# Attention and two gated MLPs on one core: where two heads' running sums come from, and the order of squares and first weights at the end of the prologue

### What is the reference?

```python
s_pos = np.maximum(s, 0.0)
cum = np.cumsum(s_pos, axis=-1)
bias = -(cum[:, :, :, None] - cum[:, :, None, :])
scores = np.where(causal, -1000000000.0, scale * (q @ k.T) + np.minimum(bias, 0.0))
attn = softmax(scores) @ v            # per head
x = attn.transpose(0, 2, 1, 3).reshape(B * S, H * D)
# first MLP
rms = np.sqrt(np.mean(x * x, axis=-1, keepdims=True) + 1e-06)
xn = x / rms * rms_g
x = (silu(xn @ w_gate) * (xn @ w_val)) @ w_out
# second MLP, without the norm
out = (silu(x @ w2_gate) * (x @ w2_val)) @ w2_out
```

### What does the change do?

Five things. The sums of pair 0 for the keys of the four full tiles (`cum_bc[0]`) are read back from the scratch, right behind the store, ahead of the loads of pair 1's q and k; the two matmuls and the two copies that spread them are gone, and those that spread `cum_tail` use banks 0 and 1. `W0` goes from 16 items ahead of the last `SQ` of the prologue to right behind it. The last `SQ` of the first batch is made by GpSimd for tokens 384 to 575 only; the squares of tokens 0 to 383 (the first block) are made by VectorE behind its copy of the last `PV0`, and the first `R` adds them with a second matmul. The root's table is loaded on ScalarE by a small activation ahead of the wait for the sum of squares, for every `R` with b == 0. The waits of `Q`, `S` and `M` on the removed copies go or count less.

```diff
@@ -245,7 +245,7 @@
     order, rest = att[:first], att[first:]
 
     order.insert(30, ("LW", 0, 0, 0))
-    order.insert(len(order) - 16, ("W0", 0, 0, 0))
+    order.append(("W0", 0, 0, 0))
     for x in itertools.chain(*prep_order(0)):
         order += rest[:2]
         rest = rest[2:]
@@ -413,7 +413,7 @@
         ones = sb(ctx, "ones", [P, P])
         g_col = sb(ctx, "g_col", [P, KT])
         eps_col = sb(ctx, "eps_col", [P, 1])
-        table_col = sb(ctx, "table_col", [P, 1])
+        table_col = sb(ctx, "table_col", [P, 2 * len(BLOCK_HALVES)])
         psum = ctx.enter_context(nc.psum_tensor("psum", [P, 8, 512], FP32))
 
         one = ExitStack()
@@ -514,6 +514,7 @@
         act_taken = sem("act_taken")
         sq_made = sem("sq_made")
         sq_added = sem("sq_added")
+        sq_first = sem("sq_first")
         ss_ready = sem("ss_ready")
         rms_done = sem("rms_done")
         rinv_done = sem("rinv_done")
@@ -574,8 +575,7 @@
 
 
 
-        spread_copies = [(cum_tail[:, FULL * P:S], psum[:, 2, 0:TAIL]), (cum_tail[:, 0:FULL * P], psum[:, 3, 0:FULL * P])]
-        spread_copies += [(cum_bc[0][:, hh, 0:FULL * P], psum[:, hh, 0:FULL * P]) for hh in range(2)]
+        spread_copies = [(cum_tail[:, FULL * P:S], psum[:, 0, 0:TAIL]), (cum_tail[:, 0:FULL * P], psum[:, 1, 0:FULL * P])]
 
 
         def pt_tile(pt, hh, i):
@@ -850,11 +850,12 @@
             load_rows(sp, 0, kf, k_raw)
             sp.wait_ge(cum_made, 1)
             sp.dma_start(cum_dram, cum).then_inc(cum_stored, 16)
+            sp.wait_ge(cum_stored, 16)
+            load_cum(0)
             load_rows(sp, 1, qf, q_raw)
             load_rows(sp, 1, kf, k_raw)
             sp.wait_ge(zeroed, 2)
             load_v(0)
-            sp.wait_ge(cum_stored, 16)
             load_cum(1)
             load_v(1)
             for kind, a, b, c in order:
@@ -943,10 +944,8 @@
                         x = cum_tail[:, FULL * P:S]
                         nc.gpsimd.tensor_tensor(x, x, mask_t[:, :], ALU.add).then_inc(mask_done, 1)
                     else:
-                        if b == FULL - 1 and a:
-                            pool.wait_ge(cum_loaded[a % 2], (a // 2 + a % 2) * 32)
-                        elif b == FULL - 1:
-                            pool.wait_ge(cum_copied, 4)
+                        if b == FULL - 1:
+                            pool.wait_ge(cum_loaded[a % 2], (a // 2 + 1) * 32)
                         else:
                             pool.wait_ge(z_done, 2 * unit(a, b))
                         apart(pool)
@@ -977,11 +976,16 @@
                             apart(pool)
                         nc.gpsimd.tensor_tensor(dst, src, src, ALU.mult).then_inc(sq_added, 1)
                     else:
-                        nc.gpsimd.tensor_tensor(sq[:, :], src, src, ALU.mult).then_inc(sq_made, 1)
+
+                        c0 = W if a == BATCH_PAIRS - 1 else 0
+                        if a == BATCH_PAIRS + 1:
+                            pool.wait_ge(ss_ready, 1)
+                            apart(pool)
+                        nc.gpsimd.tensor_tensor(sq[:, c0:S], src[:, c0:S], src[:, c0:S], ALU.mult).then_inc(sq_made, 1)
                         pool.wait_ge(sq_made, bb * (BATCH_PAIRS - 1) + tile)
                         pool.wait_ge(sq_added, a)
                         apart(pool)
-                        nc.gpsimd.tensor_tensor(dst, dst, sq[:, :], ALU.add).then_inc(sq_added, 1)
+                        nc.gpsimd.tensor_tensor(dst[:, c0:S], dst[:, c0:S], sq[:, c0:S], ALU.add).then_inc(sq_added, 1)
                 elif kind == "W0":
                     gv_lo(0)
                 elif kind == "G" and c == 0:
@@ -1092,6 +1096,12 @@
                     apart(dve)
                     dst = x_t[:, tile, batch_col(bb) + tok:batch_col(bb) + tok + toks]
                     nc.vector.tensor_copy(dst, psum[:, ring_bank[n], 0:toks]).then_inc(ring_done, 1)
+                    if (kind, a) == ("PV0", BATCH_PAIRS - 1):
+                        ring_taken(dve, n)
+                        dve.wait_ge(sq_added, a)
+                        apart(dve)
+                        x = x_t[:, tile, 0:W]
+                        nc.vector.tensor_tensor(sq[:, 0:W], x, x, ALU.mult).then_inc(sq_first, 1)
                 elif kind == "Q":
                     n = ring_use[kind, a, b, c]
                     copies = qkt_copies(a, b, ring_bank[n])
@@ -1374,16 +1384,20 @@
                                              accum_out=den[slot][:, hh:hh + 1]).then_inc(exp_done, 1)
                 elif kind == "R":
                     r = rms0[a] + b
+                    if r == 0:
+                        act.wait_ge(const_made, 3)
+
+                    if b == 0:
+                        nc.scalar.activation(table_col[:, 2 * a:2 * a + 1], eps_col[:, :], ACT.Sqrt)
                     act.wait_ge(ss_ready, r + 1)
                     if r == 0:
-                        act.wait_ge(const_made, 3)
                         apart(act)
                     x = tok_cols(sq_sum, a, b)
                     nc.scalar.activation(x, halved(psum[:, rms_bank(a, b), 0:W], a, b), ACT.Sqrt, bias=eps_col[:, :], scale=1.0 / DM
                                          ).then_inc(rms_done, 1)
                 elif kind == "RV" and b == BLOCK_HALVES[a] - 1:
 
-                    nc.scalar.activation(table_col[:, :], eps_col[:, :], ACT.Tanh)
+                    nc.scalar.activation(table_col[:, 2 * a + 1:2 * a + 2], eps_col[:, :], ACT.Tanh)
                 elif kind == "R2":
                     act.wait_ge(ring_ready, ring_use[kind, a, b, c] + 1)
                     nc.scalar.activation(tok_cols(sq_sum, a, b), psum[:, ring_bank[ring_use[kind, a, b, c]], 0:W], ACT.Sqrt,
@@ -1527,11 +1541,11 @@
             pe.wait_ge(const_made, 4)
             pe.wait_ge(cum_made, 1)
             for n, (dst, src) in enumerate(spread_copies):
-                keys = (slice(FULL * P, S), slice(0, FULL * P))[min(n, 1)]
-
-                for hh, part in ((0, slice(0, TAIL)), (1, slice(TAIL, P))) if n < 2 else ((n - 2, slice(0, P)),):
+                keys = (slice(FULL * P, S), slice(0, FULL * P))[n]
+
+                for hh, part in ((0, slice(0, TAIL)), (1, slice(TAIL, P))):
                     base = ident[0:HEADS, hh:hh + 1]
-                    pick = bass.AP(base.tensor, base.offset, [base.ap[0], [0, part.stop - part.start]])
+                    pick = bass.AP(base.tensor, base.offset, [base.ap[0], [0, TAIL]])
                     mm = nc.tensor.matmul(src[part, :], pick, cum[:, keys], start=True, stop=True)
                 mm.then_inc(cum_spread, 1)
 
@@ -1556,8 +1570,6 @@
                 if kind == "Q":
                     if b == 0:
                         pe.wait_ge(qk_loaded[a % 2], (a // 2 + 1) * 128)
-                    if (a, b) == (0, 2):
-                        pe.wait_ge(cum_copied, 1)
                     apart(pe)
                     if b < 2:
                         src = (q_raw, k_raw)[b][a % 2]
@@ -1578,7 +1590,7 @@
                     if n == 0:
                         pe.wait_ge(zeroed, 6)
                     elif n == 1:
-                        pe.wait_ge(cum_copied, 4)
+                        pe.wait_ge(cum_copied, 2)
                     elif n == PLAIN * TILES:
                         pe.wait_ge(zeroed, 15)
                     apart(pe)
@@ -1644,7 +1656,11 @@
                     nc.tensor.matmul(psum[:, bank, 0:W], ones[:, :], tok_cols(sq_sum, a, b), start=True, stop=True).then_inc(ring_ready, 1)
                 elif kind == "R":
                     last = ((BLOCK_FIRST[a] + b + 1) * W - 1) // S
-                    pe.wait_ge(sq_added, (last + 1) * BATCH_PAIRS)
+                    if a == 0:
+                        pe.wait_ge(sq_added, BATCH_PAIRS - 1)
+                        pe.wait_ge(sq_first, 1)
+                    else:
+                        pe.wait_ge(sq_added, (last + 1) * BATCH_PAIRS)
                     bank = rms_bank(a, b)
                     if a == 0:
                         ring_taken(pe, ring_held[bank])
@@ -1657,8 +1673,10 @@
                         ph = a * MLPS - 1
                         pe.wait_ge(u_done, q0[ph] + FT * halves(ph))
                     apart(pe)
-                    nc.tensor.matmul(halved(psum[:, bank, 0:W], a, b), ones[:, :], tok_cols(sq_sum, a, b), start=True, stop=True
-                                     ).then_inc(ss_ready, 1)
+                    mm = nc.tensor.matmul(halved(psum[:, bank, 0:W], a, b), ones[:, :], tok_cols(sq_sum, a, b), start=True, stop=a > 0)
+                    if a == 0:
+                        mm = nc.tensor.matmul(psum[:, bank, 0:W], ones[:, :], sq[:, 0:W], start=False, stop=True)
+                    mm.then_inc(ss_ready, 1)
                 elif kind in "GgUu":
                     n, g = a * FT + b, kind in "Uu"
                     bank, x_sp, w_sp = gate_bank(a, b, c) + g, xs1, gv_sp[(a * FT + b) % GV_RING]
```

### Where does the old version spend its time?

The page is one execution under the profiler, slowest core; times in us unless marked ns, Lnnn a source line. Parts: engine busy times, 40 slices in busy tenths (PEclk is TensorE's granted clock), DMA queues, the critical chain, the costliest instruction groups (busy, mean ns, idle before and its releaser), DMA issues.

```text
span 1105.2 us, 19198 instructions
## 1 busy us (share of the span) xinstructions
PE 1068.8 (97%) x6152; PEld 955.9 (86%) x6152; DVE 695.6 (63%) x1341; ACT 612.8 (55%) x1314; POOL 690.3 (62%) x748
## 2 busy tenths in 40 slices
PE   7988999999999999988899999999999999999998
PEld 3656998997788888877799999999779999999986
DVE  5665742455355536868498745888877875488742
ACT  3776563655466657655365544555555655356532
POOL 2674576656566865755488682786836869268731
PEclk9988999999999999999999999999999999999999
DMA  5753554444554553412422231123321223112211
GB/s 137 182 138 90 147 147 127 109 126 128 155 135 126 138 152 90 117 59 93 126 59 77 77 96 39 58 65 90 95 96 39 77 79 96 56 40 77 77 39 58
DMA packets 183619, 108.07 MB, mean 98 GB/s; under 512 B 64800, under 2 KB 163104, under 8 KB 183520
## 3 DMA queue, kind: packets, MB, share of 16 engines
q1 hardware_dynamic: 182304, 106.55, 34.2%
q10 hardware_dynamic: 1216, 0.30, 0.1%
HBM read 102.02 MB, written 4.79 MB: 97 GB/s over the span
## 4 chain that ended last, share of the span: by engine, by line
PE 82%; DVE 8%; issue 3%; POOL 3%; ACT 2%; DMA 1%; DVEq 0%; SPq 0%; POOLq 0%; ACTq 0%
PE psum L1717 30%; PE psum L1547 21%; PE psum L1677 19%; PE psum L1620 3%; PE psum L1638 3%; PE psum L1600 2%; DVE x_t L1195 1%; DVE u_sp L1052 1%; PE psum L1565 1%; PE psum L1628 1%; DVE probs L1120 1%; PE psum L1589 1%; DVE sq_sum L1134 1%; PE psum L1606 1%; DVE b_sp L1060 1%
## 5 line engine op out<-in xcount | busy, mean ns | idle before, releaser
L1717 PE MATMUL psum<-b_sp,a_sp 128*128 128x384 f32 x2016 | 353.0, 335 | 2.6 <-ACT p L1463 1.2
L1717 PEld LDWEIGHTS psum<-b_sp,a_sp 128*128 128x128 f32 x2016 | 348.9, 188 | 6.4 <-issue 3.5
L1677 PE MATMUL psum<-xs,gv_sp 128*128 128x384 f32 x1152 | 236.2, 348 | 0.0
L1677 PEld LDWEIGHTS psum<-xs,gv_sp 128*128 128x128 f32 x1152 | 195.7, 189 | 10.1 <-issue 6.3
L932 POOL TENSOR_TENSOR wo_sp<-raw,wo_sp 128x512 fp32r<-128x512 f32 x86 | 116.9, 1361 | 106.7 <-ACT wo_sp L1322 106.6
L925 POOL TENSOR_TENSOR gv_sp<-raw,gv_sp 128x1024 fp32r<-128x1024 f32 x48 | 116.1, 2419 | 76.1 <-ACT gv_sp L1315 76.0
L1547 PE MATMUL psum<-wo_sp,u_sp 128*128 128x512 f32 x648 | 155.5, 398 | 7.8 <-DVE wo_sp L1177 6.1
L1547 PE MATMUL psum<-u_sp,wo_sp 128*128 128x384 f32 x864 | 161.1, 342 | 0.3 <-POOL wo_sp L932 0.3
L1547 PEld LDWEIGHTS psum<-wo_sp,u_sp 128*128 128x128 f32 x648 | 120.7, 188 | 40.2 <-issue 10.8
L1547 PEld LDWEIGHTS psum<-u_sp,wo_sp 128*128 128x128 f32 x864 | 150.4, 188 | 3.2 <-issue 2.5
L1052 DVE TENSOR_TENSOR u_sp<-u_raw,u_sp 128x384 fp32r<-128x384 f32 (+1 forms) x96 | 109.0, 1135 | 63.3 <-ACT u_sp L1332 62.5
(11 more groups left out here) (121 smaller groups left out, 1470.4 us busy)
## 6 DMA issues: line engine op xcount, KB each, us to landing
raw<-in_moe_w_gate SPq DMA_DIRECT2D x96, 256.0 KB, 3.1
raw<-in_moe_w_val SPq DMA_DIRECT2D x96, 256.0 KB, 3.4
raw<-in_moe_w_out SPq DMA_DIRECT2D x96, 256.0 KB, 3.0
cum_bc<-cum_scratch SPq DMA_DIRECT2D x30, 256.0 KB, 4.1
cum_tail<-cum_scratch SPq DMA_DIRECT2D x30, 144.0 KB, 3.7
k_raw<-in_k SPq DMA_DIRECT2D x32, 128.0 KB, 2.4
v_f<-in_v SPq DMA_DIRECT2D x32, 128.0 KB, 2.7
q_raw<-in_q SPq DMA_DIRECT2D x30, 128.0 KB, 2.8
```

What stands on the lines that cost most here:

```text
L1677: mm = nc.tensor.matmul(psum[:, bank, 0:W], w_sp[:, w, int(g), kt, :], x_sp[:, x, kt, c * W:(c + 1) * W], start=kt == 0 and (w, x) == PASS ...
L1717: mm = nc.tensor.matmul(psum[:, bank, 0:W], a_sp[n % GV_RING][:, w, A_PLACE[a_name], kt, :], b_sp[:, B_PLACE[b_name], x, kt, :], start=fre ...
```

### How long did it take before?

| what | value |
|---|---|
| three timed runs | 1107.1, 1107.9, 1107.91 us; median 1107.9 |
| the profiled execution's own time | 1106.99 us |
| its span | 1105.2 us |
| PE busy | 1068.8 us, 97% of the span |
| DVE, POOL, ACT busy | 695.6, 690.3, 612.8 us |
| PE's share of the chain that ended last | 82% |
| granted TensorE clock, mean | 0.992 of full speed |

### Faster or slower?

The edit hardly moved the run time (-0.16%).

The kernel with the change takes 1106.16 us (median of 13 runs, 1104.87 to 1107.47), the kernel before in the same comparison 1107.71 us (13 runs, 1106.34 to 1109.53). The ratio is 0.9984, 95% interval [0.9977, 0.9992]: 1.6 us or 0.16% less, where 4.8 us were forecast (1102.9 us against 1107.71).

What follows compares the result with a forecast made beforehand. TensorE was taken as full from about 95 us, with GpSimd the limit at the prologue's end; 0 + 2 + 1.5 + 1 + 0.5 = 5 us gave 1102.9 us, 8 in 10 between 1099.5 and 1107.0.

Steps and rivals of the forecast that it cites:

- TensorE full from about 95 us, so the first 95 us decide: Whole kernel: TensorE is full from about 95 us, so only time taken off before then pays, and it stays off.
- TensorE's head start of 3.7 us: Start: two spreading matmuls go, 1024 of some 1600 columns, so first transposes and scores move up about 3.7 us.
- The load queue falls behind and pair 1's tail sums hold VectorE until about 29 us: Start: queue waits for the store and issues two more broadcasts, about 3 us; late tail sums hold VectorE until about 29.
- So the start nets 0, or 1 us of loss: Start: most of the 3.7 us is lost again, the start may end 1 us late; counted as 0.
- The split of the first weights behind the squares: 2 us, plus 0.5 us of clock: Prologue's end: 2.37 us GpSimd split leaves TensorE's path, 2 us counted; shorter idling may keep the clock up, 0.5 us.
- The squares by VectorE: 1.5 us: Prologue's end: first root waits for a shorter VectorE square, not GpSimd's 1.40 us add; 1.5 us net of second matmul.
- The table load ahead of the wait: 1 us: Prologue's end: the root's table load of 1.28 us goes ahead of its wait, gaining 1 us.
- The end as a whole: 5 us: Prologue's end: split, squares and table load together 4.5 us, plus 0.5 us if shorter idling keeps the clock up.

### Why was the prediction right in direction and wrong in size?

The forecast was a gain of 5 us on 1107.9 us, which is 4.8 us against the kernel before as timed beside the change: 0 from the start (pair 0's sums read back from memory and not spread by TensorE) and 5 from the prologue's end (the weights' split behind the squares, the first block's squares on VectorE, the early table load). Measured were 1.6 us. With the start's part alone the kernel took 1109.25 us, 2.0 us more than the kernel before beside it (1107.23, ratio 1.0018, interval 1.0007 to 1.0029); with the end's part alone 1104.07 us, 3.2 us less (ratio 0.9971, interval 0.996 to 0.9982). The main cause of the small gain is therefore this: reading two heads' sums back from memory makes the kernel 2 us slower where nothing was counted, and that eats more than half of what the prologue's end gives. The rest of the miss is the end, 3.2 us where 5 were counted.

- **TensorE full from about 95 us, so the first 95 us decide.** Right: from 95.3 us on TensorE is busy for 990.6 us before and 989.5 us after, and the first gate matmul moved from 95.09 to 94.07 us.
- **TensorE's head start of 3.7 us.** Right: pair 1's first scores start at 22.10 us and not 25.70.
- **The load queue falls behind and pair 1's tail sums hold VectorE until about 29 us.** Right: 28.47 us, from 27.20. The queue issued them 2.5 us later (23.91, from 21.39), where 3 were estimated.
- **So the start nets 0, or 1 us of loss.** This step failed; it measured 2.0 us of loss. It stopped at the first wait. The next pair's tail sums come through the same queue, behind six loads of weights. Before, GpSimd already waited 2.52 us for them, until 39.63 us; after, their load was issued at 35.59 us instead of 31.08 and GpSimd had them at 41.54 us, 1.9 us later, so VectorE got to pair 2 at 42.07 instead of 40.16. A head start ahead of a wait for the queue is worth nothing, while what lands later counts in full. While VectorE waited for pair 1's sums, TensorE stood still for 3.79 us, and then the granted clock was 0.50 from 30 to 32 us: four matmuls of 64x384 took 1.65 us, 0.92 before. By the trace this cost nothing more, as VectorE still waited 2.93 us at pair 2. Issuing pair 1's tail sums before pair 2's rows shows how the wait moves: VectorE started pair 1 at 23.70 us, 4.8 us earlier than in the change, then GpSimd waited 7.95 us for pair 2's tail sums, and the time was 1107.92 us. With the weight loads moved back as well the kernel took 1104.60 us, about the time of the end's part alone. The weights moved alone brought nothing (1107.90 us): pair 1's tail sums stayed late (29.02 us), and GpSimd waited 1.47 us for pair 4's.
- **The split of the first weights behind the squares: 2 us, plus 0.5 us of clock.** The two together measured 3.5 us; the mechanism holds, but it is not the whole of it, and the clock was under-sized. Before, GpSimd worked from the start of its part of the split (73.59 us, 2.37 us long) to the end of its add (81.65) with gaps of only some 0.2 us, so the split did delay the sum of squares, as forecast. The same item also stood in the way on ScalarE: TensorE's wait behind pair 4's last scores (64x128), 2.08 us, ends on VectorE, which had waited for a ScalarE copy behind ScalarE's part of the split (72.06 us, 1.05 us long). With the end's part alone that wait is 1.14 us, 0.94 less. The stretch of work behind it, up to the sum of squares, has no wait of note in either: it took 5.90 us at a granted clock of 0.50 (1.2 GHz) before and 3.34 us at 1.00 (2.4 GHz) with the end's part alone. Those 2.56 us are the clock, where 0.5 was counted; they could be had only with GpSimd free as well, which before was busy until 81.65 (an estimate from those rows, not a run). In the profiled execution of the full change the wait was 1.13 us and the clock fell nevertheless: it was at 1.2 GHz from 77 to 80 us, eight transposes took 1.97 us and not 1.42, and the stretch took 4.62 us, so 1.3 us of the 3.5 were missing. That the shorter wait is what keeps the clock up is argued, not shown: of the six profiled executions with the end's part the clock stayed up through this stretch in three and fell in three; in the two without it (the kernel before, and the start's part alone) it fell in both.
- **The squares by VectorE: 1.5 us.** Over-sized, it is about 0.6: from the end of the transposes ahead of it to the end of the sum of squares 1.85 us before, 1.29 after. Before, TensorE waited only 0.97 us for GpSimd's add of 1.40 us, and the second matmul costs 0.65 us from start to start.
- **The table load ahead of the wait: 1 us.** Wrong, it is at most 0.3. ScalarE walks the same list, and the high part of the weights' split (1.04 us), put just ahead of it by the same change, and a copy of 0.47 us held it back. In the change it started 0.41 us before the sum of squares was done; with the end's part alone 0.32 us after, as in the one run without the early load. From the end of the sum to the start of VectorE's reciprocal it took 2.05 us before, 1.92 in the change, 2.32 with the end's part alone and 2.24 in the run without the early load.
- **The end as a whole: 5 us.** By the traces 4.2 us where the clock held (22.80 us from pair 4's last scores to the gate before, 18.56 with the end alone) and 2.9 us in the profiled execution of the change (19.88); by the times 3.2 us. Of the 4.2 us, 2.56 are the clock's.

The Trainium skill, "ScalarE: Activation LUTs", section "What ACT_TABLE_LOAD costs", gives 1283 ns for a load, and every load here took 1.28 us. It adds a drain of some 1380 ns for a switch; in the kernel before the sum was done at 82.67 us, the load ran from 82.81 to 84.09 and the root began at 84.11; in the change a copy ended at 81.36 and the load began at 81.38. So no such drain stood beside this load, and the measurement decides.

Open: eight profiled executions do not say how often the clock falls in the prologue's end, or why; the times of the change spread over 2.6 us, those of the kernel before over 3.2. The three pieces of the end were not timed apart, so their sizes are read from traces. It was not tried whether the new order of loads helps the kernel before, nor whether issuing the tail sums from another engine's queue would let the head start through.

### What carries over to other kernels?

Before trading compute for a load, follow the queue that will carry the load: list what is issued behind it until the queue next runs dry, and look in the trace for every consumer that waits for that queue already; what lands later there counts in full (1.9 us here), and a head start ahead of such a wait counts nothing. An operation "put ahead of the wait" only helps if its engine is free by then, so read what stands in front of it in that engine's own order, including what the same change has put there. Where an item has a part on more than one engine, follow each: the weights' split was forecast to matter on GpSimd, and TensorE's longest wait there came from its part on ScalarE. Two halves of a change can have opposite signs; time each alone.

### What did the runs show of the hardware?

- Most single issues of a load took the queue 0.4 to 0.6 us, but with many loads in flight some issues took 2.1 us (one load, in the change, at 31.04 us), 2.8 us (two loads, in the kernel before, at 31.08) and 3.4 us (one load, with the weights moved back, at 48.77). The queue of the change lost about 2.3 us that way just ahead of pair 2's tail sums; in the change without the early table load, whose instructions are the same up to there, it did not. The timeline of the change:

```profile
31.04 2.10 SPq L834 DMA_DIRECT2D raw<-in_moe_w_gate  x1
33.19 1.26 SPq L834 DMA_DIRECT2D raw<-in_moe_w_val  x1
```

- A VectorE operation on 128x2 values, 0.16 us long at 77.98, took 2.12 us in the change (from 81.48 to 83.60 us), and ended with GpSimd's split of the weights (81.17 to 83.57). With the end's part alone it began at 78.12, inside GpSimd's add (77.99 to 78.58) and ahead of the split (78.54), took 0.49 us and ended with that add at 78.61. The Trainium skill, "SBUF — State Buffer", section "Who interferes with whom", says that a `tensor_scalar` of VectorE in a two-port mode and a GpSimd operation exclude each other for a whole instruction, the first issued going first; both cases agree with that, though no trace shows the mode. It cost the reciprocal behind it some 0.3 us (the root was done at 83.35, the reciprocal began at 83.71).
- Up to the sum of squares the change without the early table load has the same instructions on TensorE as the change itself. In its execution the clock stayed at full speed ahead of that sum and the stretch took 3.34 us (74.74 to 78.08); in that of the change the granted clock was 0.63 there and it took 4.62 us. Both had waited 1.13 us before it. That is 1.3 us of difference from the clock alone, near the whole gain.
